# Sliding-window attention with sinks: 192 keys for each half block, scores in 64x64 tiles, sinks as four last columns

**Trace summary.** How to read it: one execution, slowest core, us unless ns; L and a number is a source line. 1 busy time by engine, 2 the same in 40 slices (tenths; PEclk the granted TensorE clock), 3 DMA queues, 4 the chain that set the end, 5 groups by cost and what they waited for, 6 DMA issues and landing times.

```text
span 628.0 us, 9175 instructions
## 1 busy us (share of the span) xinstructions
PE 615.2 (98%) x3471; PEld 505.8 (81%) x3471; DVE 388.9 (62%) x747; ACT 319.4 (51%) x578; POOL 137.6 (22%) x148
## 2 busy tenths in 40 slices
PE   8899997999999999999999999999999999999997
PEld 6688886888888888888888888888888888888886
DVE  4778756999987999879998854444332222322222
ACT  5788874788666777657777532222222112222221
POOL 5735511332000000000002478885100000000000
PEclk9999999899999999999999999999999999999999
DMA  7846520211000000000000133331010000010001
GB/s 204 247 145 205 151 88 1 67 51 52 18 1 0 1 1 2 0 1 0 1 1 18 51 87 98 98 91 30 1 67 2 1 0 1 25 43 0 1 0 68
DMA packets 27742, 30.12 MB, mean 48 GB/s; under 512 B 14641, under 2 KB 15153, under 8 KB 27697
## 3 DMA queue, kind: packets, MB, share of 16 engines
q1 hardware_dynamic: 27696, 29.52, 15.5%
HBM read 26.36 MB, written 3.15 MB: 47 GB/s over the span
## 4 chain that ended last, share of the span: by engine, by line
PE 94%; DVE 2%; ACT 1%; SPq 1%; DMA 1%; issue 1%; ACTq 0%
PE ps L530 41%; PE ps L548 21%; PE ps L570 21%; PE ps L467 3%; PE ps L416 3%; PE ps L441 3%; DMA k_sb<-in_k_f_dram 1%; PE ps L497 1%; PE ps L489 1%; SPq L287 0%; ACT x_hi L686 0%; SPq L283 0%; ACT p_sb L634 0%; DVE vs_sb L884 0%; DVE qs L822 0%
## 5 line engine op out<-in xcount | busy, mean ns | idle before, releaser
L530 PE MATMUL ps<-x_hi,wi_hi 128*128 128x512 f32 x384 | 150.1, 391 | 0.0
L530 PE MATMUL ps<-x_hi,wi_lo 128*128 128x512 f32 x384 | 150.1, 391 | 0.0
L530 PE MATMUL ps<-x_lo,wi_hi 128*128 128x512 f32 x384 | 149.4, 389 | 0.0
L921 DVE TENSOR_TENSOR g_lo<-pv,g_hi 128x512 fp32r<-128x512 f32 x48 | 35.5, 740 | 171.8 <-ACT g_hi L749 171.8
L749 ACT ACTIVATE g_hi<-pv 128x512 fp32r<-128x512 f32 x48 | 30.4, 633 | 198.3 <-PE ps L570 190.4
L548 PE MATMUL ps<-g_hi,wo 128*128 128x512 f32 x384 | 127.7, 394 | 3.2 <-DVE g_lo L896 3.2
L570 PE MATMUL ps<-wo,g_hi 128*128 128x512 f32 x384 | 126.0, 390 | 0.0
L548 PEld LDWEIGHTS ps<-g_hi,wo 128*128 128x128 f32 x384 | 72.8, 190 | 18.6 <-issue 3.4
L530 PEld LDWEIGHTS ps<-x_lo,wi_hi 128*128 128x128 f32 x384 | 72.5, 189 | 15.3
L530 PEld LDWEIGHTS ps<-x_hi,wi_hi 128*128 128x128 f32 x384 | 72.2, 188 | 15.1
L530 PEld LDWEIGHTS ps<-x_hi,wi_lo 128*128 128x128 f32 x384 | 72.1, 188 | 15.0
(11 more groups left out here) (68 smaller groups left out, 781.0 us busy)
## 6 DMA issues: line engine op xcount, KB each, us to landing
raw<-in_w_in_dram SPq DMA_DIRECT2D x32, 256.0 KB, 2.8
raw<-in_w_out_dram SPq DMA_DIRECT2D x32, 256.0 KB, 2.7
v_sb<-in_v_t_dram SPq DMA_DIRECT2D x12, 256.0 KB, 3.3
out_dram<-raw SPq DMA_DIRECT2D x12, 256.0 KB, 2.3
k_sb<-in_k_f_dram SPq DMA_DIRECT2D x11, 264.0 KB, 4.4
q_sb<-in_q_f_dram SPq DMA_DIRECT2D x11, 256.0 KB, 4.5
k_sb<-in_k_f_dram SPq DMA_DIRECT2D x2, 132.0 KB, 2.4
q_sb<-in_q_f_dram SPq DMA_DIRECT2D x2, 128.0 KB, 2.4
```

The source lines that it names most:

```text
L530: last = nc.tensor.matmul(ps[:, bank, :], wt[:, f, w], xt[:, d, t], start=(k == 0), stop=(k == 3 * KT - 1))
L921: nc.vector.tensor_tensor(g_lo[:, n % 2, :], pv[:, n % 2, :], fl(g_hi[:, n % 2, :]), ALU.subtract).then_inc(glo2_done, 1)
```

**Old kernel.**

- median of 3 runs: 626.66 us (625.12 to 632.25)
- profiled execution, own time: 629.69 us
- its span: 628.0 us
- granted TensorE clock, mean of the span: 0.995
- busy: TensorE, its weight loads: 615.2 us (98%), 505.8 us (81%)
- busy: VectorE, ScalarE, GpSimd: 388.9 us (62%), 319.4 us (51%), 137.6 us (22%)
- chain that ended last, by engine: TensorE 94%, VectorE 2%, ScalarE 1%
- first step of the MLPs' second product: 109.61 us from the start

**Computes.**

```python
scores = q @ k.T / sqrt(64)
keep = (key < 4) | ((0 <= query - key) & (query - key < 128))   # 4 sinks, a window of 128
a = exp(where(keep, scores, -1e9) - max);  a = a / (sum(a) + 1e-9)
x = (a @ v), heads side by side                   # 1536 x 512
h = x @ w_in;  g = (a0 + a1 h + a2 h^2 + a3 h^3) / (1 + |b0 h| + |b1| h^2 + 1e-6)
x = g @ w_out                                     # 512 -> 2048 -> 512
out = relu(x @ w_in2)^2 @ w_out2                  # 512 -> 2048 -> 512
```

**Change tried.** Each half of a block's queries (64) now has its own 192 keys, which begin 128 keys before the half's first query. The scores of a head are made in four products instead of one: for each half, 64 queries by 192 keys, and 64 queries by the 4 sinks, which are the last four columns (196 in all). The two heads of a pair lie on rows 0 to 63 and 64 to 127, the two halves on columns 0 to 63 and 64 to 127. The probabilities are transposed in a part of 128 columns and one of 68 (64 keys and the sinks). The values are loaded four ways for each block, so that they stand against these parts: from keys 128 and 64 before the block (128 rows each), and the block's two halves with the sinks below them (68 rows). GpSimd sets the columns of ones once a block's values have landed. All instructions of the sink product go, on every engine. In the first block of a sequence the scores are 64x64 products, three or four for each head. The masks are built anew, and four weight tiles of the first MLP's second product are split ahead instead of five.

```diff
-    D = v_t.shape[2] // HEADS
-    VD = D + 2
+    VD = v_t.shape[2] // HEADS
+    D = VD - 2
     NS = n_sink
-    SEG = BLK + NS
+    HB = BLK // 2
+    WIN = BLK + HB
+    COLS = WIN + NS
+    LAST = HB + NS
...
-        k_sb = sb("k_sb", [128, KB, PAIRS, SEG], scope=att)
+        k_sb = sb("k_sb", [128, PAIRS, NT * BLK], scope=att)
         q_sb = sb("q_sb", [128, QB, PAIRS, BLK], scope=att)
-        v_sb = sb("v_sb", [128, KB, HEADS, VD], scope=att)
-
-        vs_raw = sb("vs_raw", [3 * SR, BATCH, VD], scope=att)
-        own_head = sb("own_head", [3 * SR, HEADS], scope=att)
-        vs_f = sb("vs_f", [3 * SR, BATCH, HEADS, VD], scope=att)
-        vs_sb = sb("vs_sb", [3 * SR, BATCH, HEADS, VD], f32r, scope=att)
+        ks_sb = sb("ks_sb", [128, BATCH, PAIRS, NS], scope=att)
+        mask = sb("mask", [128, 3, COLS], bf16, scope=att)
+        p_sb = sb("p_sb", [128, PB, HEADS, COLS], scope=att)
+        v_sb = sb("v_sb", [128, VB, 4, HEADS, VD], scope=att)
...
-        FREE = 5
+        FREE = 4
...
             def load_qk(i):
-                if i >= KB:
-                    sp.wait_ge(scored, PAIRS * (i - KB + 2))
-                sp.dma_start(k_sb[:, i % KB], k_f[i]).then_inc(k_in[i % KB], 16)
+                t = i % NT
+                if i >= NT:
+                    sp.wait_ge(scored, PAIRS * min(t + 2, NT))
+                sp.dma_start(k_sb[:, :, t * BLK:(t + 1) * BLK], k_f[i]).then_inc(k_in[t], 16)
                 if i >= QB:
                     sp.wait_ge(scored, PAIRS * (i - QB + 1))
                 sp.dma_start(q_sb[:, i % QB], q_f[i]).then_inc(q_in[i % QB], 16)
 
             def load_v(i):
                 b, t = divmod(i, NT)
-                if i >= KB - 1:
-                    sp.wait_ge(pv_done, PAIRS * (i - KB + 2))
-                sp.dma_start(v_sb[:, i % KB, 0:HEADS, 0:D],
-                             v_t[b, t * BLK:(t + 1) * BLK, :].rearrange("p (h d) -> p h d", d=D)).then_inc(v_in[i % KB], 16)
+                u = i % VB
+                if i >= VB:
+                    sp.wait_ge(pv_done, PAIRS * (i - VB + 1))
+                first = t * BLK
+                if t > 0:
+                    for j in range(2):
+                        r = first - BLK + j * HB
+                        sp.dma_start(v_sb[:, u, j], v_t[b, r:r + BLK, :].rearrange("p (h d) -> p h d", d=VD)).then_inc(v_in[u], 16)
+                    sp.dma_start(v_sb[HB:LAST, u, 2:4],
+                                 v_t[b, 0:NS, :].rearrange("p (h d) -> p h d", d=VD).unsqueeze(1).broadcast_to([NS, 2, HEADS, VD])).then_inc(v_in[u], 16)
+                sp.dma_start(v_sb[0:HB, u, 2:4],
+                             v_t[b, first:first + BLK, :].rearrange("(j p) (h d) -> p j h d", j=2, d=VD)).then_inc(v_in[u], 16)
...
+            def set_ones(i):
+                pool.wait_ge(v_in[i % VB], v_loads(i))
+                nc.gpsimd.memset(v_sb[:, i % VB, :, :, D:VD], 1.0).then_inc(v_ones, 1)
+
+            set_ones(0)
...
-            for i in range(2, NB):
+            for i in range(1, NB):
+                set_ones(i)
...
-                blocks, slots, _ = window(i)
-                cols = BLK if len(slots) == 1 else SEG
+                b, t = divmod(i, NT)
                 if i == 0 and g % 2 == 0:
                     pe.wait_ge(first_in[g], 16)
                     pe.wait_ge(first_in[g + 1], 16)
                 if i > 0 and g == 0:
-                    pe.wait_ge(k_in[i % KB], loaded(i, KB))
+                    pe.wait_ge(k_in[t], loaded(i, NT))
                     pe.wait_ge(q_in[i % QB], loaded(i, QB))
+                    if i == 1:
+                        pe.wait_ge(ks_in, 16)
                 if 2 * p + 1 >= S_RING:
                     pe.wait_ge(masked, 2 * p + 2 - S_RING)
-                for a in range(2):
-                    rows = slice(D * a, D * (a + 1))
-                    last = nc.tensor.matmul(ps[:, s_bank(2 * p + a), 0:len(slots) * cols].rearrange("p (j k) -> p j k", k=cols),
-                                            q_sb[rows, i % QB, g, :], k_sb[rows, blocks, g, 0:cols], start=True, stop=True)
+
+                def score(a, half, c, keys):
+                    rows, outs = slice(D * a, D * (a + 1)), slice(HB * half, HB * (half + 1))
+                    return nc.tensor.matmul(ps[outs, s_bank(2 * p + a), c:c + keys.shape[1]], q_sb[rows, i % QB, g, outs], keys[rows],
+                                            start=True, stop=True)
+
+                if t == 0:
+                    for half, c, k in ((0, BLK, 0), (1, HB, 0), (0, HB, HB), (1, BLK, HB)):
+                        for a in range(2):
+                            last = score(a, half, c, k_sb[:, g, k:k + HB])
+                else:
+                    for half in range(2):
+                        k = (t - 1) * BLK + half * HB
+                        for a in range(2):
+                            score(a, half, 0, k_sb[:, g, k:k + WIN])
+                    for half in range(2):
+                        for a in range(2):
+                            last = score(a, half, WIN, ks_sb[:, b, g, :])
                 last.then_inc(scored, 1)
...
+                parts = ((HB, BLK), (BLK, WIN)) if i % NT == 0 else ((0, BLK), (BLK, COLS))
                 for a in range(2):
-                    for j in range(len(window(i)[1])):
-                        c = (2 * a + j) * BLK
-                        last = nc.tensor.transpose(ps[:, bank, c:c + BLK], p_sb[:, i % PB, 2 * g + a, j, 0:BLK], ident[:])
+                    for j, (c, end) in enumerate(parts):
+                        last = nc.tensor.transpose(ps[0:end - c, bank, (2 * a + j) * BLK:(2 * a + j + 1) * BLK],
+                                                   p_sb[:, i % PB, 2 * g + a, c:end], ident[:])
                 last.then_inc(p_turned, 1)
 
             def weigh_values(p):
                 i, g = divmod(p, PAIRS)
                 half = p // 2
                 bank = O_BANK + half % O_RING
-                slots = window(i)[1]
                 pe.wait_ge(pt_ready, p + 1)
                 if g == 0:
-                    pe.wait_ge(v_in[i % KB], 16 * (i // KB + 1))
-                    if i == 0:
-                        pe.wait_ge(zeros_ready, 1)
+                    pe.wait_ge(v_ones, i + 1)
                 if half >= O_RING and p % 2 == 0:
                     pe.wait_ge(xn_ready, half - O_RING + 1)
                 if bank == X_BANK and p % 2 == 0 and i >= 1:
...
                 for a in range(2):
                     h = 2 * g + a
                     c = (h % 4) * VD
-                    for j, slot in enumerate(slots):
-                        end = i not in FAR and h % 4 == 3 and j == len(slots) - 1
-
-                        for t in range(2):
-
-                            rows = slice(64 * t, 64 * (t + 1))
-                            last = nc.tensor.matmul(ps[rows, bank, c:c + D + 1], pt_sb[:, p % PTB, a, j, rows], v_sb[:, slot, h, 0:D + 1],
-                                                    start=(i not in FAR and h % 4 == 0 and j == 0), stop=end, skip_group_check=True)
+
+
+                    if i % NT == 0:
+                        steps = ((0, 1, HB, 2), (1, 0, HB, 2), (1, 1, HB, 3))
+                    else:
+                        steps = ((0, 0, BLK, 0), (1, 0, BLK, 1), (0, 1, LAST, 2), (1, 1, LAST, 3))
+                    for n, (half, part, keys, v) in enumerate(steps):
+                        rows = slice(HB * half, HB * (half + 1))
+                        last = nc.tensor.matmul(ps[rows, bank, c:c + D + 1], pt_sb[0:keys, p % PTB, a, part, rows],
+                                                v_sb[0:keys, i % VB, v, h, 0:D + 1], start=(h % 4 == 0 and n < 2),
+                                                stop=(h % 4 == 3 and n >= len(steps) - 2), skip_group_check=True)
                 last.then_inc(pv_done, 1)
...
-                nc.tensor.matmul(ps[:, bank, 0:4 * VD], pst_sb[:],
-                                 vs_sb[:, i // NT, 4 * u:4 * u + 4, :].rearrange("p h d -> p (h d)"),
-                                 start=True, stop=False, skip_group_check=True).then_inc(o_done, 1)
...
-                    if len(window(i)[1]) == 1:
-                        row = p_sb[:, i % PB, h, 0, 0:BLK]
-                    else:
-                        row = p_sb[:, i % PB, h].rearrange("p j k -> p (j k)")
+                    row = p_sb[:, i % PB, h, HB:WIN] if i % NT == 0 else p_sb[:, i % PB, h, :]
...
-                n = len(window(i)[1])
+                n = HB if i % NT == 0 else BLK
                 act.wait_ge(p_turned, p + 1)
                 if p >= PTB:
                     act.wait_ge(pv_done, p - PTB + 1)
-                nc.scalar.activation(pt_sb[:, p % PTB, :, 0:n, :],
-                                     ps[:, t_place("p", p)[0], :].rearrange("p (a j n) -> p a j n", a=2, j=2)[:, :, 0:n, :],
+                nc.scalar.activation(pt_sb[0:n, p % PTB].rearrange("p a j n -> p (a j n)"), ps[0:n, t_place("p", p)[0], :],
```

(172 more changed lines are left out.)

**Forecast.** TensorE was taken to set the pace in the attention stage. Sink product -4.5, start -2.5, first blocks +2.8 and other scores +2.2 summed to -2.0 us: 624.7 us, range 616 to 640.

**After the run.** The kernel now needs 0.71% less time.

The kernel takes 623.91 us (median of 20 runs, 620.93 to 628.42), beside 630.29 us for the kernel before on the same chip (20 runs, 624.82 to 632.57): a ratio of 0.9929, 95% interval 0.9905 to 0.9953, so 0.7% or some 4.5 us faster (3.0 to 6.0). The executions of the kernel before fall into two groups, nine from 624.8 to 626.7 us and eleven from 630.3 to 632.6, and those of the kernel after spread from 620.93, which is the traced one, to 628.42, so the medians lie 6.4 us apart where the ratio, which is not that of the medians, gives 4.5.

What follows compares the result with a forecast made beforehand.

Steps and rivals of the forecast that it cites:

- Sink product: Attention, later blocks: TensorE drops the sink product with its transpose and gaps, 0.56 of 7.40 us, in 8 blocks: -4.5 us.
- Preparation of the sink values at the start: Kernel start: TensorE idles 2.05 us behind VectorE's preparation of sink values; most of that chain goes: -2.5 us.
- Narrower masks and exponentials: Attention stage: going from 264 to 196 columns shortens only engines off the path, as TensorE sets the pace.
- Scores of the twenty steps outside first blocks: Attention: scores go from 1.09 to 1.2 us a step, +0.11 each, +2.2 us over 20 steps.
- the price of a product of four columns: Score steps outside first blocks: sixteen sink instructions at up to 34 ns add at most 0.54 us, in part hidden.
- the estimate from columns over four tiles: Score steps outside first blocks: 8 x 192 columns for 4 x 264, four tiles at once against two: 0.79 us.
- Four tiles at once: Scores outside first blocks: wide products run on four tiles at once, against two today, taking 0.79 us a step.
- 639 us: Rival: at most two tiles run at once, scores +0.8 us a step, +16 us; slower by over 1% got 0.37.
- First blocks: First blocks of a sequence: scores 1.09 for 0.65 us, values 0.27 more; +0.7 in 4 steps, +2.8 us.
- transposes keep their number: Attention stage: the count of transposes was held unchanged, so no time was added for them.

**Why the prediction was right, and where its terms were off.**

The forecast was 624.7 us, 2.0 less than the kernel before, with 616 to 640 as the range; the kernel takes 623.91, a gain of some 4.5 us by the ratio. The main cause of the gain is the sink product that is no longer made. Taken alone out of the kernel before, with its preparation, it gave 622.29 us and a ratio of 0.992 (0.9894 to 0.9946); the whole change gives 0.9929 (0.9905 to 0.9953). All else in the change adds no gain that these intervals can show, and may have cost a little.

- **Sink product, forecast -4.5 us in eight blocks: right.** TensorE is busy through the whole of a later block, so each product taken from it shortens the block. With the sink product alone taken out, the block fell from 7.40 to 6.83 us, eight times 0.57 or 4.6 us.
- **Preparation of the sink values at the start, forecast -2.5: not borne out.** The idle time of 2.05 us, in which TensorE waits for VectorE, was read from one execution; a second trace of the same kernel has 1.06 there. After the change this wait is gone, but TensorE pauses twice for 0.7 to 0.8 us in the same stretch, for which the profile names no wait: up to the second sequence it idles 1.53 us, against 1.67 in that second trace. What the start gives beyond that cannot be told from single traces, since the dummy products that both kernels issue there took 2.2 and 3.66 us in two executions of the kernel before.
- **Narrower masks and exponentials, held to be off the path: right.** With masks and exponentials put back to 264 columns the kernel took 623.99 us, and a later block 6.64 for 6.63.
- **Scores of the twenty steps outside first blocks, forecast +0.11 us each: wrong in sign.** A step fell from 1.09 to 0.99 us, 2 us in all. What failed is above all the price of a product of four columns, set at up to 34 ns an instruction (0.41 us a step, part of it held to be hidden) from the value products, which stream 65 columns. The timeline of the kernel after shows the wide products of a step and the small ones one after the other (start us, us, engine, line, operation):

```profile
60.02 0.56 PE L378 MATMUL ps<-k_sb,q_sb 64*64 64x192 f32 x8
60.40 0.24 PE L378 MATMUL ps<-ks_sb,q_sb 64*64 64x4 f32 x8
60.49 0.53 PE L378 MATMUL ps<-k_sb,q_sb 64*64 64x192 f32 x8
60.72 0.36 DVE L740 CUSTOM_DVE_ANT_0 p_sb<-ps,mask 128x196 f32<-128x196 f32 x1 [0.24 <-PE ps L378]
60.84 0.24 PE L378 MATMUL ps<-ks_sb,q_sb 64*64 64x4 f32 x8
61.02 1.09 PE L414 MATMUL ps<-ident,p_sb 128*128 128x128 f32 x8
```

  Durations overlap, so starts are what counts: 0.38 and 0.35 us for the wide ones (0.73; the estimate from columns over four tiles was 0.79), 0.09 and 0.18 for the small ones (0.27 for sixteen, 17 ns each). The Trainium skill, page "TensorEngine Tiling (Array Packing)", section "Instruction Overhead", gives each product an overhead of about 60 cycles, however few its columns. By that figure, as an estimate, it would be 25 ns at 2.4 GHz; here instructions on four tiles in turn took less, 17 ns each, and that section does not say what tiles in turn do to the overhead.
- **Four tiles at once, on which the forecast stood against 639 us: right.** With every score product put on one row group, so that only two tiles were left, the scores of such a step took 1.91 us for 0.99. The Trainium skill, page "TensorEngine Tiling (Array Packing)", section "Tiling Modes", lists the 64x64 form as four tiles and says that tiles operate independently; this run agrees.
- **First blocks, forecast +0.7 us a step: right in size, for wrong reasons.** The scores were to rise by 0.44 us a step and fell by 0.02 (0.64 to 0.62): thirty-two small instructions overlap on four tiles, and their price cannot be taken from products on two. The values rose about as forecast, by 0.29 (0.61 to 0.90). But "transposes keep their number" was false there: two parts a head in place of one make eight for four in a step, 0.99 us for 0.59, which the diff says and the forecast left out. That is 0.67 a step, 2.7 us in four; that it equals the forecast is luck, one error against another.

The sum by what was measured: -4.6 for the sink product, -2.0 for the scores and +2.7 for the first blocks make -3.9 us, within the timed 3.0 to 6.0. These three can be checked where TensorE is busy throughout, from the first scores of the second sequence to the MLP: there they give -2.3, -1.0 and +1.3, together -2.0, and the stretch fell from 40.54 us in the second trace of the kernel before to 38.67, by 1.87. In the first sequence and at the start the two traces differ by another 3.43 us. The same terms would give 2.0 of these once more, and 1.3 are the dummy products, which belong to the execution; that is an estimate, as this stretch holds pauses and products at half pace. So the forecast of -2.0 had the sink product and the four tiles right, had the scores wrong by 4.2 us in all, and counted at the start a gain of 2.5 that the traces do not show. That the time came within 1 us of it is in part luck: these two errors cancel in part, and the 626.66 us from which it was reckoned were the median of three runs, where twenty gave 630.29. What the scores won, the first blocks lost.

**What to carry to other kernels.**

Where one engine is busy through a whole stage, count only the instructions that leave that engine's queue: a product that seemed small (two instructions a block, and their transpose) was worth as much, taken out alone, as the whole change, and a quarter fewer columns on two other engines gave nothing that could be measured. When a reshaping pays in the common case, count every instruction of the rare case as well, here the first block of each sequence. Price a small product from one that runs on as many tiles, and read a wait at the start of a kernel from two traces before it goes into a sum.

**What the runs showed of the hardware that was not expected.**

- Instructions with 64 rows by 64 columns of weights and 4 streamed columns cost 17 ns each on four tiles in turn (sixteen in 0.27 us), half of the 34 ns of one of 65 columns on two (32 in 1.08 us).
- Loading the values four ways (32 transfers of 264 KB for 12 of 256) filled the DMA: from the first scores of the second sequence to the MLP its share rose from 0.57 to 0.97 (173 to 265 GB/s), and TensorE was still busy for all of that time. Whether a next gain on TensorE would meet this limit, no run tests.
- With all scores on one row group TensorE kept about half its pace for the first 47 us, seen in transposes of 1.90 us for 1.02, while the granted clock in the profile's rows for 20 to 40 us is 1.00. In the other traces here such a stretch ends before 19 us. Why is open.
